# The order of gather and head transfers, and VectorE instead of ScalarE and GpSimd for the output sum, in an attention, feed-forward and expert kernel

## The edit

In SyncE's queue, the DMA transpose of tile 2 stands ahead of the waits for the tables, and the loads of the second half of the weights (`load_weights(..., 1)`) come one tile later. On GpSimd, the store of tile g comes first, then the gather of x for tile g + 4 (before: for tile g + 3, ahead of the store), then the gather of the old output rows. ScalarE no longer scales the output and GpSimd no longer adds to it: VectorE does both in one instruction (`add_output`, which was there for the first two tiles and the last), behind the joining of tile g + 1. ScalarE's `meta_x` load stands earlier in the step, and it evicts the hidden tile of the end inside its last step. VectorE's release of the first joins is moved to before its first sum.

```diff
@@ -540,13 +540,6 @@
                         alone(sp, w_lo_done[p], part_of(word, W_E, 3) * 2 + q + 3)
                         load_raw(part_of(word, W_NEXT, 3), p, q)
 
-            sp.wait_ge(tab2_done, 1)
-            alone(sp, got_x[1], 32)
-            words = [word_of(sp, g) for g in range(4)]
-            pair = entry(sp, T_PAIR, 0, PAIR_LOW, PAIR_HIGH)
-
-            prior = entry(sp, T_PRIOR, 0, PAIR_LOW - 1, PAIR_HIGH - 1)
-
             def turn_hidden(g):
 
                 for h in range(2):
@@ -560,23 +553,28 @@
 
             sp.wait_ge(x2_stored, 16 * NCH)
             turn_hidden(2)
+            sp.wait_ge(tab2_done, 1)
+            alone(sp, got_x[1], 32)
+            words = [word_of(sp, g) for g in range(4)]
+            pair = entry(sp, T_PAIR, 0, PAIR_LOW, PAIR_HIGH)
+
+            prior = entry(sp, T_PRIOR, 0, PAIR_LOW - 1, PAIR_HIGH - 1)
+
             load_weights(words[0], 0)
             load_weights(words[1], 0)
-            load_weights(words[0], 1)
             load_weights(words[2], 0)
-            load_weights(words[1], 1)
             turn_hidden(3)
             load_weights(words[3], 0)
-            load_weights(words[2], 1)
+            load_weights(words[0], 1)
+            load_weights(words[1], 1)
             with sp.Fori(1, prior) as i:
-                old, this = word_of(sp, 2 * i + 1), word_of(sp, 2 * i + 2)
                 turn_hidden(2 * i + 2)
-                load_weights(this, 0)
-                load_weights(old, 1)
-                old, this = this, word_of(sp, 2 * i + 3)
+                load_weights(word_of(sp, 2 * i + 2), 0)
+                load_weights(word_of(sp, 2 * i), 1)
                 turn_hidden(2 * i + 3)
-                load_weights(this, 0)
-                load_weights(old, 1)
+                load_weights(word_of(sp, 2 * i + 3), 0)
+                load_weights(word_of(sp, 2 * i + 1), 1)
+            load_weights(word_of(sp, 2 * pair - 2), 1)
             load_weights(word_of(sp, 2 * pair), 0)
 
             alone(sp, sent_y[0], pair * 16 + 16)
@@ -673,19 +671,12 @@
                 pool.indirect_dma_start(out=out[:, :], out_offset=rows, in_=ysb[:, s, :], in_offset=None,
                                         bounds_check=N - 1, oob_is_err=False).then_inc(sent_y[s], 16)
 
-            def add_rows(i, s):
-
-                alone(pool, y_free, 2 * i + s + 2)
-                alone(pool, got_prev[s], i * 16)
-                pool.tensor_tensor(ysb[:, s, :], ysb[:, s, :], prev[:, s, :], ALU.add).then_inc(y_done, 1)
-
             def step(i, s, gather=True):
 
                 word = word_of(pool, 2 * i + s + 1)
+                send_rows(s, y_free, 2 * i + s + 2)
                 if gather:
-                    gather_x(1 - s, i + s + 2, 2 * i + s + 2)
-                add_rows(i, s)
-                send_rows(s, y_done, 2 * i + s + 1)
+                    gather_x(s, i + 3, 2 * i + s + 3)
                 old_rows(1 - s, i + s + 1, word)
 
             gather_x(0, 1, 0, LEAD_CHUNKS * TOK)
@@ -711,14 +702,14 @@
             gather_x(0, 3, 3)
             send_rows(1, y_free, 3, meta_y)
             prior = entry(pool, T_PRIOR, 0, PAIR_LOW - 1, PAIR_HIGH - 1)
-            pool.sem_inc(y_done, 2)
             pool.wait_ge(tab2_done, 1)
             old_rows(0, 2, word_of(pool, 2))
             pool.sem_inc(taken[1], 1)
+            gather_x(1, 3, 4)
             with pool.Fori(1, prior) as i:
                 for s in range(2):
                     step(i, s)
-            step(prior, 0)
+            step(prior, 0, False)
             step(prior, 1, False)
             with pool.If(entry(pool, T_TWO, 0, 0, 1)):
                 old_rows(1, pair + 1, word_of(pool, 2 * pair + 1))
@@ -1337,20 +1328,15 @@
 
                 act.dma_start(dst[:, s, :], lists[bass.ds(block_of(word) * P, P), :]).then_inc(done, 16)
 
-            def scale_output(i, s):
-
-                act.wait_ge(m2_done, 2 * i + s + 1)
-                alone(act, sent_y[s], i * 16)
-                alone(act, taken[s], i + s)
-                nc.scalar.activation(ysb[:, s, :], y_ps[s], ACT.Copy, scale=rows_y[:, s, 1:2].bitcast(F32)
-                                     ).then_inc(y_free, 1)
-
-            def step(i, s, last=False):
+            def step(i, s, gathered=False, last=False):
 
                 g = 2 * i + s
                 split_joined(g)
                 if not last:
                     flatten(g + 1, 0)
+                if not gathered:
+                    alone(act, got_x[s], i * 16 + 32)
+                    load_rows(meta_x, s, word_of(act, g + 4), ld_mx[s])
                 after = word_of(act, g + 1)
                 split_weights(after, 0)
                 split_tile(g + 2, s)
@@ -1360,9 +1346,8 @@
                     flatten(g + 1, 1)
                 split_weights(word_of(act, g), 1)
                 next_rows(i, s, after)
-                alone(act, got_x[s], i * 16 + 32)
-                load_rows(meta_x, s, word_of(act, g + 4), ld_mx[s])
-                scale_output(i, s)
+                if last:
+                    split_hidden(TURNED_FROM + 1, None, hE_hi)
 
             def split_second(p, q):
 
@@ -1424,19 +1409,16 @@
             with act.Fori(1, prior) as i:
                 step(i, 0)
                 step(i, 1)
-            step(prior, 0)
-            step(prior, 1, True)
+            step(prior, 0, True)
+            step(prior, 1, True, True)
 
             this, after = word_of(act, 2 * pair), word_of(act, 2 * pair + 1)
-            split_hidden(TURNED_FROM + 1, None, hE_hi)
             with act.If(entry(act, T_TWO, 0, 0, 1)):
                 split_weights(after, 0)
                 relu(2 * pair + 1, TURNED_FROM + 1)
                 split_weights(this, 1)
                 next_rows(pair, 0, after)
                 split_hidden(TURNED_FROM + 2, 2 * pair)
-            alone(act, ld_mx[0], pair * 16 + 32)
-            alone(act, ld_mx[1], pair * 16 + 32)
 
 
         @block.vector
@@ -1903,13 +1885,13 @@
 
             dve.wait_ge(x2_stored, 16 * NCH)
             dve.sem_inc(y_free, 1)
+            dve.sem_inc(hid_joined, 2 * TURNED_FROM)
             add_output(0, 0, False)
             split_hidden(1)
             split_second(0, 1)
+            split_second(1, 0)
             split_tile(3, 1)
             add_output(0, 1, False)
-            dve.sem_inc(hid_joined, 2 * TURNED_FROM)
-            split_second(1, 0)
             split_second(1, 1)
 
             def split_weights(word, p):
@@ -1940,16 +1922,19 @@
 
             def step(i, s, end=False):
                 g = 2 * i + s
-                join_hidden(g)
                 split_weights(word_of(dve, g + 1), 0)
                 split_tile(g + 2, s)
                 split_weights(word_of(dve, g), 1)
                 if end:
                     split_hidden(g + 1, hE_hi, [t[:, :, :] for t in hE_lo])
+                else:
+                    join_hidden(g + 1)
+                add_output(i, s)
 
             dve.wait_ge(tab_done, 1)
             dve.wait_ge(tab2_done, 1)
             prior = entry(dve, T_BEFORE, 0, PAIR_LOW - 2, PAIR_HIGH - 2) + 1
+            join_hidden(2)
             with dve.Fori(1, prior) as i:
                 step(i, 0)
                 step(i, 1)
```

More of the change, by code:

```diff
@@ L332, in build @@
         ld_hid = [sem(f"ld_hid{h}") for h in range(2)]
-        hT_hi_done, hT_lo_done, m2_done, y_done = (sem(n) for n in ("hT_hi_done", "hT_lo_done", "m2_done", "y_done"))
+        hT_hi_done, hT_lo_done, m2_done = (sem(n) for n in ("hT_hi_done", "hT_lo_done", "m2_done"))
         def at_least(eng, s, count):
```

## What the kernel has to compute

```python
attn_out = attention(q, k, v)                      # causal with decay, no softmax: (4, 8, 576, 64)
x = attn_out.transpose(0, 2, 1, 3).reshape(2304, 512)
h = x @ w_in                                       # (2304, 2048)
x = (maximum(h, 0) + log1p(exp(-abs(h)))) @ w_out  # (2304, 512)
noisy = x @ w_gate + log1p(exp(x @ w_noise)) * noise
top2, top2_w = the two largest of 8 and their weights
for e in range(8):
    for k in range(2):
        mask = top2[:, k] == e
        h = maximum(x[mask] @ w1[e], 0)            # (n, 1024)
        out[mask] += top2_w[mask, k] * (h @ w2[e]) # (n, 512)
```

## The kernel as it stood

| | before |
|---|---|
| time, median of 3 | 1004.8 us (1004.48 to 1006.12) |
| profiled execution: its time, its span | 1005.05 us, 1003.2 us |
| TensorE matmul busy | 967.4 us, 96% |
| VectorE busy | 471.7 us, 47% |
| ScalarE busy | 489.8 us, 49% |
| GpSimd busy | 292.0 us, 29% |
| granted TensorE clock, 535 to 655 us | 0.97 |
| granted TensorE clock, 655 to 835 us | 0.98 |
| granted TensorE clock, 835 to 985 us | 1.00 |

### Its profile

How to read it: one execution, slowest core, us unless ns; L and a number is a source line. 1 busy time by engine, 2 the same in 40 slices (tenths; PEclk the granted TensorE clock), 3 DMA queues, 4 the chain that set the end, 5 groups by cost and what they waited for, 6 DMA issues and landing times.

```text
span 1003.2 us, 21675 instructions
## 1 busy us (share of the span) xinstructions
PE 967.4 (96%) x5550; PEld 825.3 (82%) x5551; DVE 471.7 (47%) x926; ACT 489.8 (49%) x765; POOL 292.0 (29%) x275
## 2 busy tenths in 40 slices
PE   9999999999999999999996999999989989999996
PEld 8889998998998989989875887887877777888885
DVE  3666532433433424446573333464478566433342
ACT  2237755555555555566623333454566555433341
POOL 4540000020100200200353343444464445434443
PEclk9999999999999999999998999999999999999999
DMA  8873440000000000143228455467588675445541
GB/s 302 288 230 126 161 165 1 1 32 1 1 31 0 0 31 0 37 184 126 85 38 271 95 120 114 105 190 184 133 271 281 194 176 134 101 114 116 119 96 35
DMA packets 128557, 117.61 MB, mean 117 GB/s; under 512 B 99565, under 2 KB 105069, under 8 KB 124400
## 3 DMA queue, kind: packets, MB, share of 16 engines
q1 hardware_dynamic: 105792, 88.52, 30.5%
q0 software_dynamic: 10912, 27.84, 9.6%
q10 hardware_dynamic: 11808, 0.68, 0.8%
HBM read 81.04 MB, written 20.37 MB: 101 GB/s over the span
## 4 chain that ended last, share of the span: by engine, by line
PE 83%; DMA 8%; issue 3%; DVE 2%; SPq 2%; POOL 1%; ACT 1%; POOLq 0%; ACTq 0%; DVEq 0%
PE bank L876 25%; PE bank L878 25%; PE bank L877 25%; DMA xg<-x_rows,meta_x 4%; DMA out<-ysb,rows_y 2%; PE bank L773 2%; PE bank L968 2%; PE bank L784 1%; DMA turned_h<-flat 1%; SPq L558 1%; POOL ysb L680 1%; PE bank L799 1%; DMA kbuf<-kN 1%; PE bank L926 1%; DMA prev<-out,rows_y 1%
## 5 line engine op out<-in xcount | busy, mean ns | idle before, releaser
L633 POOL DMA_INDIRECT lists<-rec,slot x36 | 35.7, 992 | 378.7 <-DVE slot L1612 369.5
L876 PE MATMUL bank<-ew,hT_hi 128*128 (+1 forms) x320 | 130.7, 408 | 9.0 <-DVE hT_lo L1938 9.0
L876 PE MATMUL bank<-ew,xgT_hi 128*128 (+1 forms) x328 | 129.9, 396 | 4.6 <-issue 3.6
L876 PE MATMUL bank<-xs_hi,mw 128*128 128x384 f32 x384 | 129.9, 338 | 0.0
L878 PE MATMUL bank<-xs_hi,mw 128*128 128x384 f32 x384 | 129.6, 337 | 0.0
L877 PE MATMUL bank<-xs_lo,mw 128*128 128x384 f32 x384 | 128.9, 336 | 0.0
L878 PE MATMUL bank<-ew,xgT_lo 128*128 (+1 forms) x328 | 127.9, 390 | 0.0
L877 PE MATMUL bank<-ew,xgT_hi 128*128 (+1 forms) x328 | 127.7, 389 | 0.0
L877 PE MATMUL bank<-ew,hT_hi 128*128 (+1 forms) x320 | 126.7, 396 | 0.0
L878 PE MATMUL bank<-ew,hT_lo 128*128 (+1 forms) x320 | 126.7, 396 | 0.0
L1933 DVE COPY joined<-turned_h 128x512 uint16<-128x512 uint16 x152 | 68.8, 533 | 112.7 <-PE bank L878 98.0
(11 more groups left out here) (242 smaller groups left out, 1739.1 us busy)
## 6 DMA issues: line engine op xcount, KB each, us to landing
raw<-w_ex SPq DMA_DIRECT2D x32, 1024.0 KB, 5.8
stage<-w_ff SPq DMA_DIRECT2D x16, 512.0 KB, 3.5
out<-blank SPq DMA_DIRECT2D x3, 1536.0 KB, 11.0
x_rows<-x2sb SPq DMA_DIRECT2D x6, 768.0 KB, 4.1
kbuf<-kN SPq DMA_DIRECT2D x16, 256.0 KB, 4.6
vbuf<-vN SPq DMA_DIRECT2D x16, 256.0 KB, 5.3
qbuf<-qT SPq DMA_DIRECT2D x15, 256.0 KB, 5.1
kTd<-kT SPq DMA_DIRECT2D x9, 256.0 KB, 6.8
```

The costliest lines, as they stand in the source:

```text
L633: pool.indirect_dma_start(out=lists[:, :], out_offset=bass.IndirectOffsetOnAxis(ap=slot[:, j, k:k + 1], axis=0), in_=rec[:, j, k, :], in_o ...
L876: pe.matmul(o, a_hi, b_hi, start=first, stop=False)
```

## Measured

The kernel now needs 1.1% more time.

The changed kernel takes 1017.06 us (median of 4, 1014.09 to 1017.28) against 1005.14 us for the kernel before. The ratio of the two is 1.0111, with a 95% interval of 1.009 to 1.0132: the changed kernel is slower by about 11 us. The forecast was 988.5 us.

What follows compares the result with a forecast made beforehand. TensorE bounds the expert stage; only its 21.7 us of waits and the clock lost behind them can return. 8 + 7 + 1.5 + 2.5 = 19 us, less 3, about 16 net: 988.5 us, range 980 to 999.

Steps and rivals of the forecast that it cites:

- the 3 us set aside: Expert stage: second-half weight loads one tile later stall ScalarE at short experts, VectorE's add blocks on old rows; 3 us lost.
- the strongest way to the other side: Single-tile experts: the late load, 5.8 us to land, stalls ScalarE four or five times, giving 1009 us; slower 0.09.
- The gathers of x: Expert stage: x gathered right behind the store, one tile further on, gains perhaps 4 us room; 7 of 9.7 us back.
- The sum on VectorE: Expert stage: taking the sum off ScalarE and GpSimd buys nothing by itself; VectorE's add can block on old rows.
- The head: Tiles 2 and 3: transposes queue behind four weight loads; tile 2 before the tables, two loads before tile 3; 8 us back.
- The end: Last hidden tile: ScalarE no longer waits for the product before evicting; old rows then limit; 1.5 of 3.0 us back.
- The clock: After waits TensorE runs near half speed, 0.43 us a product against 0.24; fewer waits give 2.5 us back.

Runs made afterwards that it cites:

- head and end alone: Kernel before, with tile 2's transpose ahead of the table waits, two loads before tile 3's, and the last hidden tile evicted earlier: 994.93 us, ratio 0.9932.

## Review

### Why the prediction was wrong

**The main cause.** The change is slower because the loads of the second half of the weights come one tile later, behind the next DMA transpose. Where short experts follow each other, ScalarE, which has to split them, then waits for them: three times between 751 and 785 us, 22.1 us in all, and TensorE waits 21.3 us behind it for the hidden tile (`hT_lo`). With these loads alone put back, the changed kernel took 0.9989 of the time before instead of 1.0111, so they cost some 12 us. Put into the old kernel by themselves they cost 2.05%, 20 us.

**The step that failed** was the 3 us set aside for late loads and the blocking sum together. It was not read from rows. The kernel before issues 20 raw loads within 655 to 860 us, while TensorE works through 17 tiles, and up to three in a row between two transposes, as its SyncE queue shows:

```profile
744.10 3.29 SPq L501 DMA_DIRECT2D raw<-w_ex  x3
750.96 4.50 SPq L558 DMA_TRANSPOSE turned_h<-flat  x2
756.34 5.66 SPq L501 DMA_DIRECT2D raw<-w_ex  x3
```

A load of 1024 KB takes 5.6 us to land there (median). One tile's delay leaves no slack in such a stretch. What was named as the strongest way to the other side, a stall of ScalarE on late loads, is what happened. It stood at 1009 us with "four or five" stalls; there were three, but of 3.0, 7.1 and 11.95 us, where the forecast had counted 5.8 us for a landing. The longest goes round a ring: ScalarE's copy of the hidden tile at 772.17, its transpose at 773.24, the issue of the load at 777.10, its landing of 5.60 us, and ScalarE's split at 785.03. The chance of 0.09 for slower was far too low for a mechanism seen beforehand.

**The gathers of x (7 us forecast).** In the whole change TensorE's wait for x fell from 10.1 to 1.1 us. But the order of gathers did not do it alone: in the old kernel it left the wait at 9.9 us and made the kernel 0.41% slower, since the old rows are gathered behind x, and GpSimd's wait for them rose from 3.7 to 93.3 us. The prediction counted what moved forward, not what moved back. With the sum on VectorE the same order matters much more: there TensorE waits 26.4 us for x in the old order and 1.1 us in the new one.

**The sum on VectorE (forecast to buy nothing, with its risk inside the 3 us).** It buys less than nothing. With head and end as changed and the loads early, moving the sum and the order of gathers together took the ratio from 0.9932 to 0.9989, some 5.7 us. With the old order of gathers the sum on VectorE costs 2.1% (0.9932 to 1.0146): it stands behind weight splits and a join, the store waits for it, and GpSimd's gathers wait in order behind the store. With the sum moved ahead of the join the ratio was 1.0047, so the join makes about half of the 2.1%; the other half was not taken apart. The new order of gathers returns most of the 2.1%. Neither part can be priced without the other.

**The head (8 us forecast).** The prediction had the transposes of tiles 2 and 3 both behind four weight loads. Only those of tile 3 were; those of tile 2 stood at 523.60 us, ahead of the loads and behind the waits for the tables (512.61 us in the changed kernel), and TensorE's waits were 2.4 us for tile 2 and 6.6 us for tile 3. Its main line was right all the same: the wait for `hT_lo` there is gone. Alone the head brought 5.2 us (ratio 0.9948, 0.9928 to 0.9968), and where the rest of the 9.0 us went is open. In its profile one wait for x grew to 6.9 us, but with head and end together the longest was 2.8 us and the kernel no slower, so that wait is not the reason in every run.

**The end (1.5 us forecast).** The order of the eviction alone gave almost nothing. From the end of the second product of the last tile but one to the end of the span it took 14.2 us before (from 988.98 us) and 14.0 us with head and end alone changed; in the medians it cannot be told from zero (0.9948 and 0.9932 with overlapping intervals). TensorE's 3.0 us went, and the last gather of old rows became the limit, as forecast, but it took nearly all of them back. In the changed kernel the same stretch took 12.3 us (from 1002.82), and 12.2 us with the loads put back. So some 2 us at the end came only with the sum on VectorE, one instruction in place of ScalarE's scaling and GpSimd's sum ahead of the last gather of old rows. All these are single profiles.

**The clock (2.5 us forecast back).** It went the other way: 0.93 against 0.98 in 655 to 835 us, and 0.98 again with the late loads undone. After the 10.7 us wait TensorE's products took 0.43 us instead of 0.24, half of full speed, 1.2 GHz instead of 2.4, for about 3.7 us (792.07 to 795.78 us). At the head 0.97 rose to 1.00 in 535 to 655 us, but 1.00 fell to 0.95 in 500 to 535 us.

**The sum.** Head -5.2, end -1.6, sum and gathers +5.7, late loads +12.2: +11.1 us, against +11.2 us measured (1.11% of 1005.14). That they close proves nothing: they are the differences along one row of kernels from before to after, so they must add up to the whole. Each carries an interval of about 2 us to either side, and the end's -1.6 is not told from zero.

### What to carry to other kernels

Before a prefetch is moved later by one step, find the stretch where the data are used up fastest, not the average: here 20 loads fell on 17 tiles, and the slack that the long experts have was not there. When a transfer is put ahead of another in an in-order queue, price the one that is now behind. Work moved from one engine to another keeps its own time but takes on its new neighbours' waits: a sum of 0.75 us cost from 0.3% to 2.1% by the order of the gathers beside it (the 0.3% not clear of zero), and moved a few microseconds later it took the kernel's ratio from 0.9989 to 1.0604. The kernel without it, with head and end alone, was 0.68% faster than before.

### What the runs showed of the hardware

VectorE's instructions beside GpSimd's sum were longer than expected, and shorter without it. The same two instructions from 530 us on, before and after (line, what, count | busy us, mean ns of one | idle before):

```profile
L1938 DVE SCALAR_TENSOR_TENSOR hT_lo<-joined,hT_hi 128x512 fp32r<-128x512 f32 x76 | 75.2, 1017 | 1.5
L1933 DVE COPY joined<-turned_h 128x512 uint16<-128x512 uint16 x149 | 67.7, 535 | 111.4 <-PE bank L878 98.0 <-DMA turned_h<-flat 13.3
```

```profile
L1920 DVE SCALAR_TENSOR_TENSOR hT_lo<-joined,hT_hi 128x512 fp32r<-128x512 f32 x74 | 50.8, 691 | 2.0
L1915 DVE COPY joined<-turned_h 128x512 uint16<-128x512 uint16 x148 | 56.0, 454 | 105.2 <-PE bank L869 93.8 <-DMA turned_h<-flat 11.2
```

1017 ns became 691 and 535 became 454 with the sum gone from GpSimd. Every other run falls on one side or the other: 858 to 1042 ns and 508 to 542 ns in those with the sum on GpSimd, 690 to 692 ns and 454 to 460 ns in those with it on VectorE. These two rows are 36 us less, which is why VectorE is busy for less although it has 38 more sums of 0.75 us. The other way round, a GpSimd copy of two words per partition, 0.19 us in the median, took 2.30 us beside a weight split on VectorE (in the changed kernel with the late loads alone put back; first VectorE's, then GpSimd's timeline):

```profile
787.50 2.29 DVE L1904 TENSOR_TENSOR ew<-raw,ew 128x2048 f32 x1 [3.24 <-ACT ew L1319]
```

```profile
787.53 2.30 POOL L659 COPY rows_y<-meta_y 128x2 int32<-128x2 int32 x1
```

Both end within 0.04 us of each other. The Trainium skill, page "SBUF — State Buffer", section "SBUF: two separate sides", says that the port pair which VectorE and GpSimd share is an exclusive lock, held for a whole instruction. These rows agree with it. The copy stands ahead of the gather of old rows, so a weight split can also lengthen GpSimd's way to them, here by 2.1 us; no run took that share apart.
